# Token-major keys by VectorE in 32x32 blocks, state times queries in four quarters of TensorE, and y in two half banks: one change to a kernel of gated linear attention and two expert layers

## The chip, the cores and the metric

The kernel runs on one core of a Trainium2 chip. Its engines are named as in the profile: PE is TensorE's matmuls, PEld its weight loads, DVE is VectorE, ACT is ScalarE, POOL is GpSimd and SP is SyncE, whose queue issues all DMAs here. The metric is the device time of one execution in microseconds (us), as the median of several runs.

## The reference

Inputs q, k, v and alpha are float32 of 4 batches, 8 heads, 768 tokens and 48 features a head. The weights are 384x2048 and 2048x384, twice.

```python
for t in range(S):
    state = alpha[:, :, t, :, None] * state + einsum('bhd,bhe->bhde', k[:, :, t], v[:, :, t])
    y[:, :, t] = einsum('bhd,bhde->bhe', q[:, :, t], state)
x = y as [3072 tokens, 384]
h = x @ w_in;  sp = log1p(exp(h));  x = (h * tanh(sp)) @ w_out        # first layer
h = max(x @ w_in2, 0);              x = (h * h) @ w_out2              # second layer
```

## The kernel before

**Attention** is worked in 24 chunks of 128 tokens, six for each batch. Heads lie in four pairs: the features of a pair's first head are on partitions 0 to 47 and of its second on 64 to 111, and for each pair there are 128 columns of tokens. For a chunk s, in the order of the work:

- `att_scan`, `att_decay` and `att_scale` on DVE make the decayed keys `kk` (one buffer) and queries `qq` (two) by running products of alpha. `qq_ready` tells that both are there.
- `att_keys` on PE turns the keys to token-major with four 128x128 transposes into `bank_t`, and ACT copies that to `kk_tok` (`att_kk_tok`).
- `att_scores` on PE multiplies keys and queries into `bank_a` (first heads) and `bank_b` (second heads): the two halves of the rows work side by side. It waits until y of the chunk before has been read out of the two banks (`y_ready`). `att_mask` on DVE masks both banks into `score`, and `att_keep` scales the old state to `kept`.
- `att_values` on PE first adds kept state times queries (L346, left out for the first chunk of a batch, here called fresh) and then score times values (L352), into the same banks. ACT copies y out of `bank_a` and DVE out of `bank_b`, 48 partitions x 512 columns each (L456, L604).
- `att_state` on PE makes the state's increment from `kk_tok` and values (L366), in `up_ps[1]`, and DVE adds it to `kept` (L598, `state_ready`).
- SP moves y to the layer's layout (`move_y`), and `att_x` on ACT and DVE splits it into a high and a low part, `x_hi` and `x_lo`.

**The layers** run in 13 token tiles (seven for the first layer, six for the second) of 16 iterations each. The first two tiles are 256 tokens wide (iterations 0 to 31), the others 512. An iteration `it` is `up(it)`, nine matmuls into `up_ps[it % 2]`, and, three iterations later, `down(it)`, nine matmuls into `acc_ps`. Between them ACT applies the gate twice (h and `g_hi`) and DVE subtracts (`split_g`, `g_lo`, L621). `h` has two slots, so the gate of an iteration waits for the `split_g` two iterations earlier. In iterations 0 to 16 DVE also splits the weights (`split_weights`, L637): two in each of 1 to 7, one in each of 8 to 16.

**The order** is written out by hand. `chunk_at(it, step)` says which chunk's step falls on an iteration. From chunk 3 on, scores of chunk s stand at iteration 4s-6 and values of s at 4s-2, so each fourth iteration of PE holds: up, values(s), state(s), keys(s+1), scores(s+1), down. Before the change `SCAN` (scan and decay) is at 4s-9 and `SCALE` at 4s-8. Chunks 0 to 2 (`EARLY`) come before the iterations. Each engine works strictly through its own list. In an iteration, DVE's order is `split_g(it-1)`, y and state of a chunk, keep and mask of the next, scan, scale, split weights, decay, x.

Lines around the change:

```python
pe.wait_ge(qq_ready, s + 1)          # att_keys
wait(pe, state_ready, before(s))
wait(pe, kktok_ready, before(s))
...
wait(pe, y_ready[half], before(s))   # att_scores
```

Of the kernel before, what the change touches and what calls it, by code (L numbers as in the profile page):

```python
# [10 lines left out]
P = 128  # L11
BATCH, HEADS, SEQ, HD = 4, 8, 768, 48
DM = HEADS * HD
FF = 2048
# [20 lines left out]
Q = 16  # L35
MOVES = 4
IT2 = N1 * MT
LAST = (N1 + N2) * MT
# [10 lines left out]

SCAN, SCALE, SCORES, VALUES, INPUT = -3, -2, 0, 4, 8  # L50

# [7 lines left out]
def build(nc, q, k, v, alpha, w1_in, w1_out, w2_in, w2_out, out):  # L59
    mid = nc.dram_tensor("mid_dram", [N2, P, KD, TILE], F32, kind="Internal").ap()  # L60
    with ExitStack() as ctx:
# [46 lines left out]
        class Room:  # L108

            def __init__(self, banks, inc, kk, qq):
                self.a, self.b, self.t = (self.pairs(b[:, :]) for b in banks)
                self.kk_flat, self.qq_flat = kk, qq
                self.kk, self.qq = self.pairs(kk), self.pairs(qq)
                self.inc = inc[:, 0:PAIRS * HD].rearrange("p (a e) -> p a e", a=PAIRS)

            @staticmethod
            def pairs(x):
# [7 lines left out]
                 Room(banks, bank_t, kk[:, :], qq[:, 0, :]))  # L127
        rooms = [Room(banks, up_ps[1], kk[:, :], qq[:, i, :]) for i in range(2)]

        def room_of(s):  # L130
            return early[s] if s < EARLY else rooms[s % 2]

        def before(s):

            return (0, 0, 1)[s] if s < EARLY else s

        def queries_before(s):
# [19 lines left out]
            sem("score_done"), sem("kkT_done"), sem("kktok_ready"), sem("scorea_ready"), sem("scoreb_ready"))  # L157
        kept_ready, y_done, inc_done, state_ready = (
            sem("kept_ready"), sem("y_done"), sem("inc_done"), sem("state_ready"))
        y_ready = [sem(f"y_ready{i}") for i in range(2)]  # L160
        xhi_ready, xlo_ready = sem("xhi_ready"), sem("xlo_ready")
# [40 lines left out]
        def _(sp):  # L202
# [10 lines left out]
            def move_y(s):  # L213


                wait(sp, xlo_ready, s - 1)
                for half in range(2):
                    sp.wait_ge(y_ready[half], s + 1)
                    rows = slice(half * HP, half * HP + HD)
                    sp.dma_start(x_new[half * HD:(half + 1) * HD, s % 2, :, :],  # L220
                                 y[rows, s % 2, 0:KD * P]).then_inc(y_moved[s % 2], Q)
                    to = 2 * HD + half * HD // 3
                    sp.dma_start(x_new[to:to + HD // 3, s % 2, :, :],
                                 y[rows, s % 2, KD * P:W]).then_inc(y_moved[s % 2], Q)
# [91 lines left out]
        def _(pe):  # L316
            def att_keys(s):
                room = room_of(s)
                pe.wait_ge(qq_ready, s + 1)
                wait(pe, state_ready, before(s))  # L320
                wait(pe, kktok_ready, before(s))
                for p in range(PAIRS):
                    last = pe.transpose(room.t[:, p, :], room.kk[:, p, :], ident[:, :])  # L323
                last.then_inc(kkT_done, 1)

            def att_scores(s):
                room = room_of(s)
                pe.wait_ge(qq_ready, s + 1)
                for half in range(2):
                    wait(pe, y_ready[half], before(s))  # L330
                for p in range(PAIRS):
                    for row, bank in ((0, room.a), (HP, room.b)):
                        last = pe.matmul(bank[:, p, :], room.kk[row:row + HD, p, :],  # L333
                                         room.qq[row:row + HD, p, :], start=True, stop=True)
                last.then_inc(score_done, 1)

            def att_values(s):

                room, slot, fresh = room_of(s), s % 2, s % CPB == 0
                pe.wait_ge(scorea_ready, s + 1)  # L340
                pe.wait_ge(scoreb_ready, s + 1)
                if not fresh:
                    pe.wait_ge(kept_ready, s + 1)
                    for p in range(PAIRS):
                        for row, bank in ((0, room.a), (HP, room.b)):
                            pe.matmul(bank[row:row + HD, p, :], kept[row:row + HD, p, :], room.qq[row:row + HD, p, :],  # L346
                                      start=(p == 0), stop=False, skip_group_check=True)
                pe.wait_ge(v_loaded[slot], loads(s) * Q)
                for p in range(PAIRS):
                    for half, bank in ((0, room.a), (1, room.b)):  # L350
                        col = (2 * p + half) * HD
                        last = pe.matmul(bank[half * HP:half * HP + HD, p, :], v_in[:, slot, col:col + HD],  # L352
                                         score[:, half, p, :], start=(fresh and p == 0), stop=(p == PAIRS - 1),
                                         skip_group_check=True)
                last.then_inc(y_done, 1)

            def att_state(s, it=None):
                room, slot = room_of(s), s % 2
                pe.wait_ge(kktok_ready, s + 1)
                if it is not None:  # L360

                    pe.wait_ge(ghi_ready, it)
                for p in range(PAIRS):
                    for half in range(2):
                        col, row = (2 * p + half) * HD, half * HP
                        last = pe.matmul(room.inc[row:row + HP, p, :], kk_tok[:, p, row:row + HP],  # L366
                                         v_in[:, slot, col:col + HD], start=True, stop=True)
                last.then_inc(inc_done, 1)

            def up(it):  # L370
# [4 lines left out]
                else:  # L375
                    pe.wait_ge(h_ready, it - 1)
                if (s := chunk_at(it - 1, VALUES)) is not None:
                    pe.wait_ge(state_ready, s + 1)
                if n in (0, N1):
# [36 lines left out]
            for it in range(LAST):  # L416
# [6 lines left out]
                if (s := chunk_at(it, VALUES)) is not None:  # L423
                    att_values(s)
                    att_state(s, it)
                if (s := chunk_at(it, SCORES)) is not None:
                    att_keys(s)
                    att_scores(s)
# [6 lines left out]
        def _(act):  # L435
# [14 lines left out]

            def att_y(s, half):
                room, slot = room_of(s), s % 2
                rows, bank = slice(half * HP, half * HP + HD), (room.a, room.b)[half]
                act.wait_ge(y_done, s + 1)
                wait(act, y_moved[slot], s // 2 * MOVES * Q)
                act.activation(room.pairs(y[rows, slot, :]), bank[rows, :, :], ACT.Copy).then_inc(y_ready[half], 1)  # L456

# [58 lines left out]
            for it in range(LAST):  # L516
# [9 lines left out]
                if (s := chunk_at(it, VALUES)) is not None:  # L526
                    att_y(s, 0)
                if (s := chunk_at(it, SCORES)) is not None:
                    att_kk_tok(s)
                if it < 8:  # L530
# [15 lines left out]
        def _(dve):  # L546
            def att_scan(s):
                room, slot = room_of(s), s % 2
                dve.wait_ge(a_loaded[slot], loads(s) * Q)
                wait(dve, score_done, before(s))  # L550
                dve.tensor_tensor_scan(room.kk_flat[:, ::-1], a_in[:, slot, 1:W + 1][:, ::-1],  # L551
                                       g_first[:, :, :].rearrange("p a t -> p (a t)")[:, ::-1], 0.0,
# [7 lines left out]
            def att_decay(s):  # L560
                room, slot = room_of(s), s % 2
                dve.wait_ge(inv_ready, s + 1)
                wait(dve, y_done, queries_before(s))
                dve.tensor_tensor_scan(room.qq_flat, a_in[:, slot, 0:W], f_first[:, :, :].rearrange("p a t -> p (a t)"),
                                       0.0, ALU.mult, ALU.add).then_inc(f_scanned, 1)

            def att_scale(s):
# [6 lines left out]
                dve.tensor_tensor(room.qq_flat, q_in[:, slot, :], room.qq_flat, ALU.mult).then_inc(qq_ready, 1)  # L574

            def att_keep(s):
                wait(dve, state_ready, s)
                wait(dve, y_done, s)
                if s % CPB == 0:
# [7 lines left out]
            def att_mask(s):  # L587
                room = room_of(s)
                dve.wait_ge(score_done, s + 1)
                wait(dve, y_done, s)  # L590
                keep = causal[:, :].rearrange("p (a t) -> p a t", a=1).to_broadcast([P, PAIRS, P])
# [8 lines left out]
            def att_y(s):  # L600
                slot, rows = s % 2, slice(HP, HP + HD)
                dve.wait_ge(y_done, s + 1)
                wait(dve, y_moved[slot], s // 2 * MOVES * Q)
                dve.tensor_copy(Room.pairs(y[rows, slot, :]), room_of(s).b[rows, :, :]).then_inc(y_ready[1], 1)  # L604

# [59 lines left out]
            for it in range(LAST):  # L665
# [8 lines left out]
                if (s := chunk_at(it, SCORES)) is not None:  # L674
                    att_keep(s)
                    att_mask(s)
                if (s := chunk_at(it, SCAN)) is not None:
                    att_scan(s)
# [79 lines left out]
```

## Time and profile before

| | |
|---|---|
| time, median of 3 runs | 924.76 us (923.4 to 925.3) |
| the profiled execution's own time | 923.48 us |
| its span, first to last instruction | 921.8 us |
| granted TensorE clock, mean | 1.000 |
| PE busy | 895.1 us, 97% |
| PEld busy | 752.0 us, 82% |
| DVE busy | 401.4 us, 44% (60% to 90% in the first four slices of 40) |
| ACT busy | 302.5 us, 33% |

Busy times are sums over the span. The wait that ends last in a stage is read from that stage's own stretch of the trace.

### The profile page before, as it was taken

To read this page: it belongs to the slowest core of one execution; us is meant where nothing else is said; L and a number is where in the kernel's file an instruction comes from. 1 tells how busy PE (TensorE), PEld (TensorE's weight loads), DVE (VectorE), ACT (ScalarE), POOL (GpSimd) and SP (SyncE) were. 2 spreads that over 40 slices of the span, in tenths; PEclk is the share of its full clock that TensorE was granted. 3 is DMA by queue.
4 is the path that set the end of the run, shared out by engine and by line. 5 is a ranking of instruction groups with operands and counts; after the bars stand their busy time and mean duration, and the time that the engine had idled before them with its cause. 6 is when DMAs were issued, how large, how long until landed. Compare 5 with 4: busy or idle time off the path is not lost.

```text
span 921.8 us, 13293 instructions
## 1 busy us (share of the span) xinstructions
PE 895.1 (97%) x5340; PEld 752.0 (82%) x5340; DVE 401.4 (44%) x690; ACT 302.5 (33%) x595; POOL 2.0 (0%) x11
## 2 busy tenths in 40 slices
PE   7999999999999999999999999999999999999998
PEld 6988987777777777778888888888888888888887
DVE  7976655444444444442224345433333333343322
ACT  3643232223223332232243343332322322322322
POOL 0000000000000000000000000000000000000000
PEclk9999999999999999999999999999999999999999
DMA  7843222112211211010341120010010200000000
GB/s 229 295 125 112 80 82 79 52 52 95 76 54 52 87 52 52 21 58 11 118 137 52 52 86 0 1 69 1 34 36 0 69 1 1 35 0 1 35 1 34
DMA packets 34318, 55.97 MB, mean 61 GB/s; under 512 B 3921, under 2 KB 22609, under 8 KB 34257
## 3 DMA queue, kind: packets, MB, share of 16 engines
q1 hardware_dynamic: 34256, 55.13, 18.6%
q8 instruction: 42, 0.69, 0.3%
q14 instruction: 20, 0.16, 0.1%
HBM read 40.96 MB, written 9.44 MB: 55 GB/s over the span
## 4 chain that ended last, share of the span: by engine, by line
PE 94%; issue 2%; DVE 2%; DMA 1%; SPq 0%; ACT 0%; DVEq 0%
PE acc_ps L401 43%; PE up_ps L383 14%; PE up_ps L384 14%; PE up_ps L385 14%; PE bank_a L333 2%; PE bank_a L352 2%; PE bank_a L346 2%; PE bank_t L323 1%; PE up_ps L366 1%; DVE kk L551 0%; DVE win_lo L637 0%; DMA att_in<-alpha 0%; DMA x_new<-y 0%; DVE score L593 0%; DVE qq L574 0%
## 5 line engine op out<-in xcount | busy, mean ns | idle before, releaser
L401 PE MATMUL acc_ps<-g_hi,wout_hi 128*128 128x512 f32 (+1 forms) x624 | 235.2, 377 | 0.6 <-DVE wout_lo L637 0.6
L383 PE MATMUL up_ps<-x_hi,win_hi 128*128 128x512 f32 (+1 forms) x624 | 232.8, 373 | 0.2 <-DVE x_lo L609 0.2
L401 PE MATMUL acc_ps<-g_hi,wout_lo 128*128 128x512 f32 (+1 forms) x624 | 232.7, 373 | 0.0
L384 PE MATMUL up_ps<-x_lo,win_hi 128*128 128x512 f32 (+1 forms) x624 | 232.6, 373 | 0.0
L401 PE MATMUL acc_ps<-g_lo,wout_hi 128*128 128x512 f32 (+1 forms) x624 | 232.6, 373 | 0.0
L385 PE MATMUL up_ps<-x_hi,win_lo 128*128 128x512 f32 (+1 forms) x624 | 232.5, 373 | 0.0
L621 DVE TENSOR_TENSOR g_lo<-h,g_hi 128x512 fp32r<-128x512 f32 (+1 forms) x208 | 134.1, 645 | 109.0 <-ACT g_hi L471 108.9
L615 DVE TENSOR_TENSOR h<-h 128x512 f32<-128x512 f32 x96 | 66.4, 692 | 243.4 <-ACT h L476 243.4
L469 ACT ACTIVATE h<-up_ps 128x512 f32<-128x512 f32 (+1 forms) x112 | 60.1, 537 | 270.7 <-PE up_ps L385 267.7
L476 ACT ACTIVATE h<-up_ps 128x512 f32<-128x512 f32 x96 | 57.4, 598 | 262.9 <-PE up_ps L385 262.9
L401 PEld LDWEIGHTS acc_ps<-g_hi,wout_hi 128*128 128x128 f32 x624 | 117.4, 188 | 23.8 <-DVE wout_lo L637 1.0
L383 PEld LDWEIGHTS up_ps<-x_hi,win_hi 128*128 128x128 f32 x624 | 117.5, 188 | 20.8 <-DVE x_lo L609 0.3
L401 PEld LDWEIGHTS acc_ps<-g_hi,wout_lo 128*128 128x128 f32 x624 | 117.4, 188 | 20.8
L385 PEld LDWEIGHTS up_ps<-x_hi,win_lo 128*128 128x128 f32 x624 | 117.6, 188 | 20.6
L384 PEld LDWEIGHTS up_ps<-x_lo,win_hi 128*128 128x128 f32 x624 | 117.6, 188 | 20.5
L401 PEld LDWEIGHTS acc_ps<-g_lo,wout_hi 128*128 128x128 f32 x624 | 117.5, 188 | 20.2
L481 ACT ACTIVATE g_hi<-h 128x512 fp32r<-128x512 f32 x96 | 59.9, 624 | 0.2 <-DVE h L615 0.2
L471 ACT ACTIVATE g_hi<-up_ps 128x512 fp32r<-128x512 f32 (+1 forms) x112 | 59.6, 532 | 0.0
L604 DVE COPY y<-bank_b 48x512 f32<-48x512 f32 x21 | 14.6, 694 | 75.3 <-PE bank_b L352 75.3
L637 DVE TENSOR_TENSOR win_lo<-stage,win_hi 128x384 fp32r<-128x384 f32 x32 | 17.3, 555 | 42.1 <-ACT win_hi L444 42.0
L323 PE MATMUL bank_t<-ident,kk 128*128 128x128 f32 x92 | 14.5, 280 | 15.9 <-issue 15.6
L551 DVE TENSOR_TENSOR_SCAN kk<-att_in,g_first 128x512 f32<-128x512 f32 x23 | 28.0, 1218 | 2.5 <-DMA att_in<-alpha 2.5
(75 smaller groups left out, 583.3 us busy)
## 6 DMA issues: line engine op xcount, KB each, us to landing
att_in<-alpha SPq DMA_DIRECT2D x24, 258.5 KB, 2.8
att_in<-k SPq DMA_DIRECT2D x24, 256.0 KB, 3.0
att_in<-q SPq DMA_DIRECT2D x24, 256.0 KB, 3.5
stage<-w_in SPq DMA_DIRECT2D x16, 384.0 KB, 5.5
stage<-w_out SPq DMA_DIRECT2D x16, 384.0 KB, 3.8
att_in<-v SPq DMA_DIRECT2D x24, 192.0 KB, 2.6
att_in<-mid_dram SPq DMA_DIRECT2D x6, 768.0 KB, 5.7
mid_dram<-res SPq DMA_DIRECT2D x5, 768.0 KB, 4.0
```

The lines of the kernel that those rows point to most:

```text
L323: last = pe.transpose(room.t[:, p, :], room.kk[:, p, :], ident[:, :])
L383: pe.matmul(bank, win_hi[:, c, w], x_hi[:, c, cols], start=(c == 0), stop=False)
L384: pe.matmul(bank, win_hi[:, c, w], x_lo[:, c, cols], start=False, stop=False)
L385: last = pe.matmul(bank, win_lo[:, c, w], x_hi[:, c, cols], start=False, stop=(c == KD - 1))
L401: last = pe.matmul(acc_ps[c][:, wide], a, b, start=(m == 0 and i == 0), stop=(m == MT - 1 and i == 2))
L469: act.activation(h[:, it % HSLOT, wide], up_ps[it % 2][:, wide], ACT.Mish).then_inc(h_ready, 1)
L471: act.activation(g_hi[:, it % GSLOT, wide], up_ps[it % 2][:, wide], ACT.Mish).then_inc(ghi_ready, 1)
L476: act.activation(h[:, it % HSLOT, :], up_ps[it % 2][:, :], ACT.Relu).then_inc(h_ready, 1)
L481: act.activation(g_hi[:, it % GSLOT, :], h[:, it % HSLOT, :], ACT.Copy).then_inc(ghi_ready, 1)
L551: dve.tensor_tensor_scan(room.kk_flat[:, ::-1], a_in[:, slot, 1:W + 1][:, ::-1], g_first[:, :, :].rearrange("p a t -> p (a t)")[:, ::-1], 0.0,
L615: dve.tensor_tensor(hs, hs, hs, ALU.mult).then_inc(squared, 1)
L621: dve.tensor_tensor(g_lo[:, it % GSLOT, wide], h[:, it % HSLOT, wide], g_hi[:, it % GSLOT, wide].bitcast(F32), ALU.subtract).then_inc(glo_ ...
```

## The change

Seven things change.

1. From chunk 3 on the keys are turned token-major on DVE (`att_tokens`): 16 transposes of 32 partitions, each over all four pairs (4 x 32 columns), from `kk` straight into `kk_tok`. PE's four transposes, their bank and ACT's copy are gone for these chunks. The step stands one iteration after the scores, after `split_g`, y, state, keep and mask of its iteration in DVE's list.
2. `kk` is thus read longer: `att_scan` also waits for `kktok_ready` of the chunk before, and scan, decay and scale come one iteration later (4s-8 and 4s-7).
3. y of a chunk lies in 256 columns of two banks: pairs 0 and 2 in `bank_a`, 1 and 3 in `bank_b`. In odd pairs the two heads change places between partitions 0 and 64, and the rows of `w_in` are reordered to match, outside the device.
4. State times queries so uses four quarters of the array: rows 0 or 64 with output partitions 0 or 64.
5. The values' matmuls go even pairs first, with `y_done` for each half. ACT copies the even half, DVE the odd one (112 partitions x 256 columns each).
6. The state's increment goes to `bank_t` instead of `up_ps[1]`. `att_state` no longer waits for the gate, `up` no longer for the state. `att_state` waits for the state of the chunk before.
7. `move_y` waits for both halves of y before its four DMAs.

```diff
-SCAN, SCALE, SCORES, VALUES, INPUT = -3, -2, 0, 4, 8
+SCAN, SCALE, SCORES, TOKENS, VALUES, INPUT = -2, -1, 0, 1, 4, 8
...
+                self.y = [b[:, 0:W // 2].rearrange("p (a t) -> p a t", a=PAIRS // 2) for b in banks[:2]]
...
-        rooms = [Room(banks, up_ps[1], kk[:, :], qq[:, i, :]) for i in range(2)]
+        rooms = [Room(banks, bank_t, kk[:, :], qq[:, i, :]) for i in range(2)]
...
+                for odd in range(2):
+                    sp.wait_ge(y_ready[odd], s + 1)
                 for half in range(2):
-                    sp.wait_ge(y_ready[half], s + 1)
...
+                def place(p, half):
+                    row = (half + p) % 2 * HP
+                    return room.y[p % 2][row:row + HD, p // 2, :]
...
-                        for row, bank in ((0, room.a), (HP, room.b)):
-                            pe.matmul(bank[row:row + HD, p, :], kept[row:row + HD, p, :], room.qq[row:row + HD, p, :],
-                                      start=(p == 0), stop=False, skip_group_check=True)
+                        for row in (0, HP):
+                            pe.matmul(place(p, row // HP), kept[row:row + HD, p, :], room.qq[row:row + HD, p, :],
+                                      start=(p < 2), stop=False, skip_group_check=True)
...
-                last.then_inc(y_done, 1)
-
-            def att_state(s, it=None):
+                for odd in range(2):
+                    for p in range(odd, PAIRS, 2):
+                        for half in range(2):
+                            col = (2 * p + half) * HD
+                            last = pe.matmul(place(p, half), v_in[:, slot, col:col + HD], score[:, half, p, :],
+                                             start=(fresh and p < 2), stop=(p >= 2), skip_group_check=True)
+                    last.then_inc(y_done[odd], 1)
+
+            def att_state(s):
                 pe.wait_ge(kktok_ready, s + 1)
-                if it is not None:
-
-                    pe.wait_ge(ghi_ready, it)
+
+                wait(pe, state_ready, before(s))
...
-                if (s := chunk_at(it - 1, VALUES)) is not None:
-                    pe.wait_ge(state_ready, s + 1)
...
-                    att_keys(s)
                     att_scores(s)
...
-                if (s := chunk_at(it, SCORES)) is not None:
-                    att_kk_tok(s)
...
                 wait(dve, score_done, before(s))
+                wait(dve, kktok_ready, before(s))
...
+            def att_tokens(s):
+
+                wait(dve, inc_done, s)
+                dve.wait_ge(kk_ready, s + 1)
+                for i in range(P // BLK):
+                    for j in range(P // BLK):
+                        feats, toks = slice(i * BLK, (i + 1) * BLK), slice(j * BLK, (j + 1) * BLK)
+                        last = dve.transpose(kk_tok[toks, :, feats], room_of(s).kk[feats, :, toks])
+                last.then_inc(kktok_ready, 1)
...
-                dve.tensor_copy(Room.pairs(y[rows, slot, :]), room_of(s).b[rows, :, :]).then_inc(y_ready[1], 1)
+                dve.tensor_copy(y_pairs(s, 1), room_of(s).y[1][0:HP + HD, :, :]).then_inc(y_ready[1], 1)
...
+                if (s := chunk_at(it, TOKENS)) is not None:
+                    att_tokens(s)
```

## Rows read from the trace of the kernel before

**Rows 1.** The page: chain that ended last by engine, and the granted clock in slices.

```profile
PEclk9999999999999999999999999999999999999999
...
PE 94%; issue 2%; DVE 2%; DMA 1%; SPq 0%; ACT 0%; DVEq 0%
```

**Rows 2.** The chain in order of time (start us, us): first down after scores.

```profile
38.59 1.27 PE acc_ps L401 x9
...
79.96 1.26 PE acc_ps L401 x9
92.74 1.26 PE acc_ps L401 x9
...
120.31 1.26 PE acc_ps L401 x9
137.05 1.26 PE acc_ps L401 x9
...
199.61 2.27 PE acc_ps L401 x9
...
221.13 2.27 PE acc_ps L401 x9
```

**Rows 3.** Timeline of PE, one fourth iteration at full width (start us, us, instruction).

```profile
237.61 0.31 PE L346 MATMUL bank_a<-qq,kept 48*48 48x128 f32 x1
237.62 0.31 PE L346 MATMUL bank_b<-qq,kept 48*48 48x128 f32 x1
237.76 0.27 PE L346 MATMUL bank_a<-qq,kept 48*48 48x128 f32 x1
...
237.87 0.27 PE L346 MATMUL bank_a<-qq,kept 48*48 48x128 f32 x1
...
238.62 0.31 PE L352 MATMUL bank_a<-score,att_in 128*48 128x128 f32 x1
...
239.53 0.62 PE L366 MATMUL up_ps<-att_in,kk_tok 128*64 128x48 f32 x16
240.93 0.63 PE L323 MATMUL bank_t<-ident,kk 128*128 128x128 f32 x4 [0.78 <-issue]
241.49 0.37 PE L333 MATMUL bank_a<-qq,kk 48*128 48x128 f32 x1
```

**Rows 4.** Timeline of DVE, the same iteration.

```profile
239.75 0.69 DVE L604 COPY y<-bank_b 48x512 f32<-48x512 f32 x1 [4.29 <-PE bank_b L352]
240.47 0.36 DVE L598 TENSOR_TENSOR state<-up_ps,kept 128x192 f32<-128x192 f32 x1
...
242.70 0.69 DVE L592 TENSOR_TENSOR score<-bank_a,causal 128x512 f32<-128x512 f32 x1 [1.48 <-PE bank_b L333]
```

**Rows 5.** Groups by line and shape: one operation of DVE at two widths.

```profile
L621 DVE TENSOR_TENSOR g_lo<-h,g_hi 128x512 fp32r<-128x512 f32 x176 | 120.9, 687 | 106.6 <-ACT g_hi L471 106.5
...
L621 DVE TENSOR_TENSOR g_lo<-h,g_hi 128x256 fp32r<-128x256 f32 x32 | 13.2, 415 | 2.4 <-ACT g_hi L471 2.4
```

**Rows 6.** Timeline of DVE at 256 columns, after the weights: mask to the split behind scale.

```profile
92.78 0.69 DVE L592 TENSOR_TENSOR score<-bank_a,causal 128x512 f32<-128x512 f32 x1 [1.48 <-PE bank_b L333]
93.39 0.68 DVE L593 TENSOR_TENSOR score<-bank_b,causal 128x512 f32<-128x512 f32 x1
...
94.46 0.42 DVE L621 TENSOR_TENSOR g_lo<-h,g_hi 128x256 fp32r<-128x256 f32 x1
94.79 1.22 DVE L551 TENSOR_TENSOR_SCAN kk<-att_in,g_first 128x512 f32<-128x512 f32 x1
...
98.92 0.42 DVE L621 TENSOR_TENSOR g_lo<-h,g_hi 128x256 fp32r<-128x256 f32 x1
```

**Rows 7.** Timeline of PE where chunk 3 enters.

```profile
36.84 0.65 PE L323 MATMUL bank_t<-ident,kk 128*128 128x128 f32 x4 [0.25 <-DVE qq L574]
```

**Rows 8.** Timeline of DVE in the same stretch.

```profile
36.70 0.55 DVE L637 TENSOR_TENSOR win_lo<-stage,win_hi 128x384 fp32r<-128x384 f32 x1
37.17 0.55 DVE L637 TENSOR_TENSOR wout_lo<-stage,wout_hi 128x384 fp32r<-128x384 f32 x1
```

More of the change, by code:

```diff
@@ L36 @@
 MOVES = 4
+BLK = 32
 IT2 = N1 * MT
@@ L127, in build, with y_pairs @@
                  Room(banks, bank_t, kk[:, :], qq[:, 0, :]))
-        rooms = [Room(banks, up_ps[1], kk[:, :], qq[:, i, :]) for i in range(2)]
+        rooms = [Room(banks, bank_t, kk[:, :], qq[:, i, :]) for i in range(2)]
         def room_of(s):
             return early[s] if s < EARLY else rooms[s % 2]
+        def y_pairs(s, odd):
+            return y[0:HP + HD, s % 2, :].rearrange("p (a o t) -> p a o t", o=2, t=P)[:, :, odd, :]
         def before(s):
@@ L157, in build @@
             sem("score_done"), sem("kkT_done"), sem("kktok_ready"), sem("scorea_ready"), sem("scoreb_ready"))
-        kept_ready, y_done, inc_done, state_ready = (
-            sem("kept_ready"), sem("y_done"), sem("inc_done"), sem("state_ready"))
-        y_ready = [sem(f"y_ready{i}") for i in range(2)]
+        kept_ready, inc_done, state_ready = sem("kept_ready"), sem("inc_done"), sem("state_ready")
+        y_done, y_ready = ([sem(f"y_{x}{i}") for i in range(2)] for x in ("done", "ready"))
         xhi_ready, xlo_ready = sem("xhi_ready"), sem("xlo_ready")
@@ L319, in att_keys @@
                 pe.wait_ge(qq_ready, s + 1)
+                wait(pe, kktok_ready, before(s))
                 wait(pe, state_ready, before(s))
-                wait(pe, kktok_ready, before(s))
                 for p in range(PAIRS):
@@ L328, in att_scores @@
                 pe.wait_ge(qq_ready, s + 1)
-                for half in range(2):
-                    wait(pe, y_ready[half], before(s))
+                for odd in range(2):
+                    wait(pe, y_ready[odd], before(s))
                 for p in range(PAIRS):
@@ L344, in att_values @@
                     for p in range(PAIRS):
-                        for row, bank in ((0, room.a), (HP, room.b)):
-                            pe.matmul(bank[row:row + HD, p, :], kept[row:row + HD, p, :], room.qq[row:row + HD, p, :],
-                                      start=(p == 0), stop=False, skip_group_check=True)
+                        for row in (0, HP):
+                            pe.matmul(place(p, row // HP), kept[row:row + HD, p, :], room.qq[row:row + HD, p, :],
+                                      start=(p < 2), stop=False, skip_group_check=True)
                 pe.wait_ge(v_loaded[slot], loads(s) * Q)
[L349 to L354, printed above, removed]
-                last.then_inc(y_done, 1)
-            def att_state(s, it=None):
+                for odd in range(2):
+                    for p in range(odd, PAIRS, 2):
[5 more added lines that the diff above has]
+            def att_state(s):
                 room, slot = room_of(s), s % 2
                 pe.wait_ge(kktok_ready, s + 1)
-                if it is not None:
-                    pe.wait_ge(ghi_ready, it)
+                wait(pe, state_ready, before(s))
                 for p in range(PAIRS):
@@ L424, in _ @@
                     att_values(s)
-                    att_state(s, it)
+                    att_state(s)
                 if (s := chunk_at(it, SCORES)) is not None:
-                    att_keys(s)
                     att_scores(s)
@@ L449, in att_kk_tok, with att_y @@
                 act.activation(kk_tok[:, :, :], room_of(s).t, ACT.Copy).then_inc(kktok_ready, 1)
[L451 to L456, printed above, removed]
+            def att_y(s, odd):
+                act.wait_ge(y_done[odd], s + 1)
+                wait(act, y_moved[s % 2], s // 2 * MOVES * Q)
+                act.activation(y_pairs(s, odd), room_of(s).y[odd][0:HP + HD, :, :], ACT.Copy).then_inc(y_ready[odd], 1)
             def att_x(s):
@@ L562, in att_decay @@
                 dve.wait_ge(inv_ready, s + 1)
-                wait(dve, y_done, queries_before(s))
+                wait(dve, y_done[1], queries_before(s))
                 dve.tensor_tensor_scan(room.qq_flat, a_in[:, slot, 0:W], f_first[:, :, :].rearrange("p a t -> p (a t)"),
@@ L574, in att_scale @@
                 dve.tensor_tensor(room.qq_flat, q_in[:, slot, :], room.qq_flat, ALU.mult).then_inc(qq_ready, 1)
+            def att_tokens(s):
[6 more added lines that the diff above has]
+                last.then_inc(kktok_ready, 1)
             def att_keep(s):
                 wait(dve, state_ready, s)
-                wait(dve, y_done, s)
+                wait(dve, y_done[1], s)
                 if s % CPB == 0:
@@ L589, in att_mask @@
                 dve.wait_ge(score_done, s + 1)
-                wait(dve, y_done, s)
+                wait(dve, y_done[1], s)
                 keep = causal[:, :].rearrange("p (a t) -> p a t", a=1).to_broadcast([P, PAIRS, P])
@@ L600, in att_y @@
             def att_y(s):
-                slot, rows = s % 2, slice(HP, HP + HD)
-                dve.wait_ge(y_done, s + 1)
-                wait(dve, y_moved[slot], s // 2 * MOVES * Q)
-                dve.tensor_copy(Room.pairs(y[rows, slot, :]), room_of(s).b[rows, :, :]).then_inc(y_ready[1], 1)
+                dve.wait_ge(y_done[1], s + 1)
+                wait(dve, y_moved[s % 2], s // 2 * MOVES * Q)
+                dve.tensor_copy(y_pairs(s, 1), room_of(s).y[1][0:HP + HD, :, :]).then_inc(y_ready[1], 1)
             def att_x(s):
@@ L741, in by_place @@
     def by_place(w):
-        heads = w.reshape(HEADS, HD, FF)
+        heads = w.reshape(HEADS, HD, FF)[[0, 1, 3, 2, 4, 5, 7, 6]]
         whole = heads[:2 * KD].reshape(KD, 2 * HD, FF)
```

## The prediction, made before the change was run

> **What bounds the kernel now.** I read the page first: 94% of the chain that ended last is PE, at the full granted clock in every slice [rows 1]. So an edit counts by what it takes from PE's list, unless it makes another engine late for PE. Next I read the chain in order of time at the first down matmul after each chunk's scores. Two such marks bound a period of four iterations and one chunk. At full width a period takes 221.13 - 199.61 = 21.52 us. At 256 columns the three periods from 38.59 to 79.96 and the two from 92.74 to 120.31 take 13.79 each; the one between them, with a fresh chunk, takes 12.78; the one into full width 16.74 [rows 2].
>
> PE's timeline then shows what one chunk costs inside its fourth iteration [rows 3]. State times queries takes 1.01 us, from 237.61 to 238.62: eight steps, each of two matmuls that start 0.01 us apart, 0.11 us from step to step (0.15 after the first). Values take 0.91. From their end at 239.53 to the scores at 241.49 it is 1.96 us, of which the state's matmuls fill some 0.4 (their record of 0.62 less its pipelined end), the four transposes 0.56 (240.93 to 241.49) and the rest is waiting, 0.78 by the row. DVE's timeline names what is waited for [rows 4]: y until 240.44, then the state's add until 240.83, and the transposes start 0.10 later. `att_keys` waits for `state_ready`.
>
> Last I looked at DVE. At full width it is idle for 4.29 us before y [rows 4]. At 256 columns it runs without a gap from the mask at 92.78 to the split at 98.92 [rows 6]. The two widths have different limits and get different sums.
>
> **State times queries in quarters.** Two row halves with one output half each run side by side today. The change gives four pairings of rows and output partitions. If all four run side by side, eight steps become four: 4 x 0.108 = 0.43 us less for each chunk that isn't fresh. Below: 0, if they go in pairs still. No row shows four at once; the nearest is L366, 16 matmuls within 0.62 us [rows 3], which shows that PE can issue them fast enough. I take 0.43.
>
> The Trainium skill (TensorEngine Tiling (Array Packing), Gotcha 1: PSUM Pressure) says that different row tiles cannot use the same PSUM bank at once, and in the changed kernel both row halves write both banks. In this trace each row half has its own bank, so nothing here tests it; by that rule the sum would be that of the pairs below.
>
> **Keys off PE, half of y, no wait for state.** From the end of values to the scores only the state's matmuls and y are left. y_done to a copy's start is 0.22 (239.53 to 239.75). DVE's copy has 256 columns in place of 512: 0.69 less 256 x 1.06 ns is 0.42. (1.06 ns a column: (687 - 415) / 256 [rows 5].) With 0.10 from DVE to PE the scores start 0.74 after the values, and the state's 0.4 lie inside. So 1.96 becomes 0.75: 1.21 us less for each chunk. The new last wait is y. ACT's half comes from the even pairs, done half a values stage earlier, and is hidden.
>
> At full width a period thus loses 1.64, or 1.21 where the values are those of a fresh chunk. From the mark at 120.31 on there are 14 periods, values of chunks 9 to 22, two of them fresh (12, 18), and the values of 23 with 0.43: 12 x 1.64 + 2 x 1.21 + 0.43 = 22.5 us, if DVE keeps up.
>
> **The transposes on DVE.** No such operation is in the trace. By the two widths [rows 5] an operation of 128 columns lasts 0.415 - 128 x 1.06 ns = 0.28 us. Two like operations start 0.61 apart although each lasts 0.69, a gain of 0.08 (92.78, 93.39 [rows 6]). But the state's add, on partition 0 after a copy on partition 64, starts 0.72 after it, 0.03 behind its end [rows 4]. Each transpose writes other partitions than the one before it, so I take the second spacing: 0.31 each, 4.95 us for a chunk. Below: 0.20 each, 3.2. Above: the rate of the scan, 1.22 us for 512 [rows 6], the slowest here: 0.14 fixed and 0.31 make 0.45, with 0.03 0.48, 7.7 a chunk.
>
> The Trainium skill (VectorE: DVE Perf Modes, Two Vector instructions with no wait between them) has a rule for this: an instruction whose start quadrant differs from the last one's is held until all before it have finished. The row of the state's add agrees with it, and by it the 3.2 would be out. That page's table of the three transpose paths (its section The three transpose paths) gives 311 ns for one of 128x128 in bf16; as an estimate from that, 0.34 each and 5.4 a chunk, the forecast would be 910.2.
>
> **What waits behind the transposes.** Behind them in DVE's list stand the next `split_g`, scan, decay, scale, and then y of the chunk and so the next scores. From a scores' start to the next one the DVE chain is: 1.21 to the mask (241.49 to 242.70 [rows 3, 4]); mask to the split behind scale 6.14 (92.78 to 98.92 [rows 6]); the transposes T; two more splits of 0.33 (94.46 to 94.79); y 0.42 and the 0.10. Sum 8.53 + T.
>
> At full width four splits cost 0.28 more each, so some 9.7 + 4.95 = 14.6 against 19.88 on PE: hidden, and hidden up to T of about 10. The period into full width has two wide splits: 14.1 against 16.74 - 1.64 = 15.10, hidden too. At 256 columns PE needs 13.79 - 1.64 = 12.15 and DVE 13.48. DVE becomes the bound there:
> - The last two narrow periods: 13.48 for 13.79, -0.31 each.
> - The fresh one: 13.48 for 12.78, +0.70.
> - The three before it also hold split weights, 0.47 each (36.70 to 37.17 [rows 8]): six, four and three of them, and the first two no x (0.47, an operation of the same width). 15.83, 14.89 and 14.89 for 13.79: +2.04, +1.10, +1.10.
> - Chunk 3's entry: PE already waits there for `qq` [rows 7]. Scan and scale come an iteration later, behind two more weights (0.94) and a split (0.33), and the keys' 0.56 is gone: +0.7.
>
> Narrow part: +5.0. The three chunks before the iterations keep PE's transposes; their first up matmul is released by DVE's x (on which nothing of this lies): 0. SP's four y DMAs wait for the later half, in a stretch with iterations to spare before x is used: 0. The loads, freed by `qq_ready`, come an iteration later and are used seven iterations after that: 0. ACT loses a copy and half of y, and is not on the chain: 0.
>
> **Sum.** -22.5 + 5.0 = -17.5. The profiled execution took 923.48 us (span 921.8 and 1.7 around it), so 906.0 by it; the median of the runs, 924.76, is 1.28 above, so **907.3**.
>
> **The rivals.**
> - *Quarters in pairs.* The row halves collide in a bank, or two pairings that share rows take turns. The 12 wide periods and the last values lose their 0.43: 12 x 0.43 + 0.43 = 5.6 less gain, 913. For it: only two at once are ever seen in L346. Against: values run two output halves on all rows and scores two row halves, so both splits work by themselves.
> - *Transposes overlap.* 0.20 each, T 3.2, chain 11.7: narrow periods are PE's again except where weights are split. The entry +0.7, then +0.3, -0.65, -0.65, -1.05, -1.64, -1.64: -4.6 in place of +5.0, 897.7. Against: the row of the state's add.
> - *Transposes are moderately slow*, 0.35 to 0.45 each: six narrow periods get longer by 16 times the excess over 0.31, 911 to 921.
> - *No net change.* At 0.48 each T is 7.7: 6 x 2.7 more in the narrow periods and 1.6 in the one into full width, where the chain is then 16.7: +17.8, so 925. From about 0.47 on, what the wide part gives is lost in the narrow one.
> - *Slower: DVE bounds the narrow tiles by more than the wide ones give back.* If a float32 block needs two passes, 0.28 + 0.28 + 0.03 = 0.59 and T is 9.4: 6 x 4.5 and 3.3 more, 937. For it: no row shows the operation. Against: every elementwise float32 row of DVE runs near one column in 1.06 ns, and only the scan is slower.
>
> **Chances and range.** My forecast 0.54 (its own range 902 to 911), pairs 0.14, overlap 0.12, moderately slow 0.06, no change 0.05, slower 0.09. Runs of this kernel differ by about 0.2%, so that is the bound of "same": faster 0.86, same 0.05, slower 0.09. The range takes in the first four cases up to 919 and leaves out the last two and the slow end of the moderate one: 897 to 919.
>
> **What would show it.** In the changed kernel's profile: L346's successor with four matmuls starting within some 0.03 us and 0.6 us from its first to the first values matmul; scores about 0.75 us after the values end, released by DVE's y; full-width periods of 19.9 us; transposes 0.31 apart. At 256 columns DVE without a gap from mask to y, periods of 13.5, and PE waiting for `qq`, y or `g_lo`. PE then idles for 2 us at a time, longer than anything in this trace behind the start, so its granted clock there is not known from rows; DVE would hide a short fall of it. Wrong would be: transposes far from 0.31, quarters in pairs, or a wide period above 20.5 because some wait other than y ends last there.

## The result, and the profile after

The change takes the median from 924.77 to 911.72 us (four runs, 910.26 to 914.7), a ratio of 0.9865 [0.9837, 0.9893]: 13.05 us faster. The forecast was 907.3, so the direction and the range (897 to 919) hold, and the gain is 4.5 us smaller than forecast. In the profiled execution the span falls from 921.8 to 909.1, by 12.7 where 17.5 was forecast.

The page of the changed kernel shows the first difference: a clock slice below full, and DVE on the chain with 9% where it had 2% [rows 1]. The last line is the new operation, with its mean of 302 ns.

```profile
PEclk9899999999999999999999999999999999999999
...
PE 86%; DVE 9%; issue 3%; DMA 1%; SPq 1%; ACT 0%; DVEq 0%
...
L593 DVE STREAM_TRANSPOSE kk_tok<-kk 32x128 f32<-32x128 f32 x336 | 101.5, 302 | 4.3
```

The marks of [rows 2], first down matmul after the scores. In the narrow tiles they are no longer on the chain, so they are read from PE's timeline:

```profile
42.23 0.58 PE L415 MATMUL acc_ps<-g_hi,wout_hi 128*128 128x256 f32 x1
...
58.15 0.39 PE L415 MATMUL acc_ps<-g_hi,wout_hi 128*128 128x256 f32 x1
...
88.11 0.39 PE L415 MATMUL acc_ps<-g_hi,wout_hi 128*128 128x256 f32 x1
...
102.03 0.58 PE L415 MATMUL acc_ps<-g_hi,wout_hi 128*128 128x256 f32 x1
...
115.68 0.38 PE L415 MATMUL acc_ps<-g_hi,wout_hi 128*128 128x256 f32 x1
```

From 129 us on the chain has them again (it starts a mark 0.07 later than the timeline, here as in the kernel before):

```profile
129.40 1.27 PE acc_ps L415 x9
...
144.56 1.27 PE acc_ps L415 x9
...
202.79 2.28 PE acc_ps L415 x9
...
222.74 2.27 PE acc_ps L415 x9
```

Three stretches, each against the kernel before. The forecast's shares are those of its sum.

| stretch | forecast | measured | worked out |
|---|---|---|---|
| to the first mark | +0.7 | +3.7 | 42.23 against 38.52 (38.59 in [rows 2] less 0.07) |
| seven narrow periods | +2.7 | +3.8 | 144.56 - 42.30 = 102.26 against 98.46 |
| from the first wide mark on | -20.9 | -20.2 | 909.1 - 144.56 against 921.8 - 137.05 |
| sum | -17.5 | -12.7 | |

So the wide part gives what it was to give, and most of the miss lies before 45 us, with a smaller part in the narrow periods.

**At full width.** PE's timeline, the same place as [rows 3]:

```profile
219.28 0.32 PE L363 MATMUL bank_a<-qq,kept 48*48 48x128 f32 x2
219.30 0.32 PE L363 MATMUL bank_b<-qq,kept 48*48 48x128 f32 x2
...
219.87 0.64 PE L370 MATMUL bank_a<-score,att_in 128*48 128x128 f32 x8
220.34 0.61 PE L370 MATMUL bank_b<-score,att_in 128*48 128x128 f32 x8
220.78 0.62 PE L382 MATMUL bank_t<-att_in,kk_tok 128*64 128x48 f32 x16
221.57 0.34 PE L343 MATMUL bank_a<-qq,kk 48*128 48x128 f32 x1 [0.17 <-DVE y L623]
```

Four matmuls start within 0.02 us, and state times queries takes 219.87 - 219.28 = 0.59 where it took 1.01. From the end of the values (220.78) to the scores it is 0.79, where it was 1.96 and 0.75 was forecast, and y is what ends it. The period is 222.74 - 202.79 = 19.95, forecast 19.88.

DVE's timeline of the same iteration, answering to [rows 4]:

```profile
221.00 0.42 DVE L623 COPY y<-bank_b 112x256 f32<-112x256 f32 x1 [3.88 <-PE bank_b L370]
221.45 0.36 DVE L618 TENSOR_TENSOR state<-bank_t,kept 128x192 f32<-128x192 f32 x1
...
225.04 5.04 DVE L593 STREAM_TRANSPOSE kk_tok<-kk 32x128 f32<-32x128 f32 x16
230.11 0.69 DVE L640 TENSOR_TENSOR g_lo<-h,g_hi 128x512 fp32r<-128x512 f32 x1
```

The copy lasts the 0.42 forecast. The 16 transposes take 230.11 - 225.04 = 5.07, 0.317 each from start to start, where 0.31 and 4.95 were forecast.

**Where chunk 3 enters.** The chain in order of time, whose last line is one matmul of the scores:

```profile
30.54 5.36 DMA stage<-w_in
35.93 0.53 ACT win_hi L457
...
37.43 1.22 DVE qq L574
...
39.48 0.69 DVE qq L584
...
40.81 0.21 PE bank_a L343
```

The split of the weights and the first matmul of the scores with what they wait for, from the timelines of DVE and PE:

```profile
36.49 0.56 DVE L656 TENSOR_TENSOR win_lo<-stage,win_hi 128x384 fp32r<-128x384 f32 x1 [1.61 <-ACT win_hi L457]
...
40.22 0.58 PE L343 MATMUL bank_a<-qq,kk 48*128 48x128 f32 x1 [4.49 <-DVE qq L584]
```

The same load and the scale in the kernel before, from the timelines of ACT and DVE:

```profile
35.72 0.53 ACT L444 ACTIVATE win_hi<-stage 128x384 fp32r<-128x384 f32 x1 [2.94 <-DMA stage<-w_in]
...
36.10 0.69 DVE L574 TENSOR_TENSOR qq<-att_in,qq 128x512 f32<-128x512 f32 x1
```

A load of weights lands at 35.9; DVE's split of it has waited 1.61 us by its row, and the decay and the scale of chunk 3 now stand behind that split. The queries are ready at 40.16 and not at 36.79. Then look at the step from one matmul of the scores to the next: 0.21 us, twice the 0.11 of the kernel before (37.64 to 37.75). The windows (stretch, length, busy time and count of PE, PEld, DVE, ACT, POOL, then the granted clock, DMA share, GB/s) say why:

```profile
38.00:40.00 2.00, 0.00 (x0) 0.00 (x0) 2.00 (x4) 1.18 (x4) 0.00 (x0) 0.99 1.05 402
40.00:46.00 6.00, 5.78 (x33) 5.55 (x34) 5.32 (x14) 0.54 (x2) 0.00 (x0) 0.50 0.81 286
...
100.00:105.00 5.00, 4.34 (x30) 4.15 (x31) 3.97 (x11) 0.08 (x1) 0.00 (x0) 0.66 0.63 199
```

PE has been idle for 4.49 us, and its granted clock is 0.50 (the level of 1.2 GHz) for the six that follow. It falls once more between 100 and 105 us, behind a gap of 2.20 in the fresh period:

```profile
100.66 0.34 PE L343 MATMUL bank_a<-qq,kk 48*128 48x128 f32 x1 [2.20 <-DVE y L623]
```

### The profile page after: what moved, and what is told of

It is laid out like the page before. It is cut to its first block, busy times and chain, and to the rows that moved or that the text cites. A ratio compares the mean times of both kernels' runs of the same rounds, so it can differ in the third digit from the quotient of the medians.

```text
span 909.1 us, 13403 instructions
## 1 busy us (share of the span) xinstructions
PE 879.9 (97%) x5256; PEld 739.8 (81%) x5256; DVE 493.3 (54%) x1026; ACT 283.9 (31%) x574; POOL 2.1 (0%) x11
## 4 chain that ended last, share of the span: by engine, by line
PE 86%; DVE 9%; issue 3%; DMA 1%; SPq 1%; ACT 0%; DVEq 0%
PE acc_ps L415 40%; PE up_ps L397 13%; PE up_ps L398 13%; PE up_ps L399 13%; DVE kk_tok L593 3%; PE bank_a L343 2%; DVE kk L561 1%; PE bank_a L370 1%; DVE y L623 1%; PE bank_b L370 1%; PE bank_a L363 1%; DVE score L613 1%; PE bank_b L343 1%; DVE g_lo L640 1%; DMA stage<-w_in 1%
## 5 line engine op out<-in xcount | busy, mean ns | idle before, releaser
L415 PEld LDWEIGHTS acc_ps<-g_lo,wout_hi 128*128 128x128 f32 x624 | 118.5, 190 | 20.2
L593 DVE STREAM_TRANSPOSE kk_tok<-kk 32x128 f32<-32x128 f32 x336 | 101.5, 302 | 4.3
L343 PE MATMUL bank_a<-qq,kk 48*128 48x128 f32 x184 | 27.1, 290 | 18.1 <-DVE y L623 11.1
L343 PEld LDWEIGHTS bank_a<-qq,kk 48*128 48x128 f32 x184 | 23.1, 194 | 20.5 <-DVE qq L584 11.7
```

The source lines that it names most:

```text
L415: last = pe.matmul(acc_ps[c][:, wide], a, b, start=(m == 0 and i == 0), stop=(m == MT - 1 and i == 2))
L593: last = dve.transpose(kk_tok[toks, :, feats], room_of(s).kk[feats, :, toks])
```

## The experiments

Ratios are to the kernel before on the same chip. "The first up" is PE's first matmul of the layers, at 24.3 us in both kernels.

### Chunk 3's scan and scale where they were

```diff
 def chunk_at(it, step):
+    if step in (SCAN, SCALE):
+        s, rest = divmod(it - step + 7, 4)
+        if rest == 0 and s == EARLY:
+            return s
+        s, rest = divmod(it - step + 6, 4)
+        return s if rest == 0 and EARLY < s < CHUNKS else None
```

> Only chunk 3's scan, decay and scale go back one iteration, to where they were before the change; chunk 3 has no transposes in front of it, so nothing stands in the way. Theory (the entry is lost because decay and scale now stand behind a weight split whose load lands late): qq of chunk 3 is ready near 36.8 us in place of 40.2, PE's wait of 4.5 us there is gone and its clock stays up; the mask starts near 39.6 in place of 42.35, and everything behind it comes 2.8 us earlier: span 906.3 in place of 909.1. Rival (DVE has the same work either way, so the order does not matter, and what is lost is only the slow clock of PE): at most 1 us, 908 or more.

Measured: 910.74 us, 0.9857 [0.9842, 0.9873], span 910.1. DVE's scale, and PE's first mark, from their timelines:

```profile
37.20 0.68 DVE L590 TENSOR_TENSOR qq<-att_in,qq 128x512 f32<-128x512 f32 x1
```

```profile
39.03 0.38 PE L421 MATMUL acc_ps<-g_hi,wout_hi 128*128 128x256 f32 x1
```

The weights land later still in this execution (ACT's split of them at 37.01), and it holds nothing: the scale is done at 37.88, PE waits 0.24 for it, and the first mark is at 39.03 in place of 42.23, though the first up is 0.88 later. From the first up that is 13.79, less even than the 14.21 of the kernel before: the whole entry loss is gone at its place. Some of it comes back at once, since DVE bounds this stretch. Two more rows of PE's timeline:

```profile
49.24 0.39 PE L421 MATMUL acc_ps<-g_hi,wout_hi 128*128 128x256 f32 x1 [3.48 <-DVE wout_lo L662]
55.33 0.34 PE L349 MATMUL bank_a<-qq,kk 48*128 48x128 f32 x1 [1.63 <-DVE y L629]
```

PE waits 3.48 for a weight split that stands behind the transposes, and the next chunk's scores come at 55.33, in the changed kernel at 57.06. From the first up that is 30.09 in place of 32.70, so the edit carries 2.6 us into the narrow periods. The total is that of the changed kernel nonetheless, within the intervals. Windows of this execution show half-clock stretches that the changed kernel doesn't have:

```profile
22.00:24.00 2.00, 2.00 (x26) 1.62 (x20) 2.00 (x5) 1.07 (x3) 0.00 (x0) 0.50 0.90 286
...
98.00:106.00 8.00, 7.06 (x41) 6.87 (x42) 6.24 (x19) 1.01 (x3) 0.00 (x0) 0.57 0.47 150
...
128.00:133.00 5.00, 5.00 (x38) 4.88 (x37) 4.23 (x12) 0.43 (x2) 0.00 (x0) 0.66 0.73 219
```

The clock is halved already at 22 us, in work that this edit doesn't touch, so that the first up comes at 25.24; and again at 98 and 128 us: the fresh period takes 14.56 (13.92 after the change), the next 14.25 (13.65) and the one into full width 16.65 (15.16). With the first up these are 3.6 us, more than the 2.6 won. Runs at one mean clock do not differ either: at 0.992 the span is 908.4 after the change and 908.0 to 909.2 with this edit. So the entry's cause is shown at its place, and that the total gains by mending it is not shown: 906.3 was expected, and the rival's 908 or more was measured.

### The weights' load ahead of the other loads

```diff
             load_weights(1, 1)
+            load_weights(0, 6)
             move_y(2)
             load_chunk(3)
             load_values(3)
-            load_weights(0, 6)
```

> The load of the weights of iteration 4 is issued in front of chunk 2's y and chunk 3's inputs, 4.5 us earlier; all else is the changed kernel. Theory (chunk 3's queries are late because this load lands at 35.9 in front of decay): DVE's wait of 1.61 for the high half of the weights is gone, qq of chunk 3 comes 1.6 earlier and PE's gap there is 2.9 in place of 4.5; everything behind is 1.6 earlier, up to 2.5 if PE's clock stays up: span 907. Rival (the two more weight splits and the split of g are all there is): qq where it is now, 909.

Measured: 912.22 us, 0.9875 [0.9858, 0.9891], span 910.3. DVE's timeline at the split that had waited 1.61, and PE's at the scores of chunk 3:

```profile
36.41 0.13 DVE L568 TENSOR_TENSOR total<-kk,att_in 128x4 f32<-128x4 f32 x1
36.47 0.55 DVE L656 TENSOR_TENSOR win_lo<-stage,win_hi 128x384 fp32r<-128x384 f32 x1
```

```profile
40.19 0.37 PE L343 MATMUL bank_a<-qq,kk 48*128 48x128 f32 x1 [2.81 <-DVE qq L584]
```

DVE doesn't wait, and PE's gap is 2.81 in place of 4.49. Here too the clock is halved from 20 to 26 us, the first up is 1.04 late (25.40), and the first mark comes at 41.96: 16.56 behind the first up, 1.31 sooner than after the change (42.23 - 24.36 = 17.87). So the load's wait accounts for some 1.3 of the entry between these two executions, and for nothing in the total: the edit missed the 907 that was expected. The size is rough. In the three other runs that keep the changed kernel's order here (row halves in pairs, transposes without a change of quadrant, wait for state) the split waits 1.76, 1.92 and 3.11 us, and the first mark comes 17.18, 17.60 and 18.67 behind the first up; 16.56 lies below all of them.

### Keys on PE while the tiles are narrow

The scores go first and the keys behind them, on PE, for chunks 3 to 8; scan and scale of these stand where they did before the change. From chunk 9 on it is the changed kernel.

```diff
+BY_DVE = 9
...
 def chunk_at(it, step):
+    if step in (SCAN, SCALE):
+        s, rest = divmod(it - step + 7, 4)
+        if rest == 0 and EARLY <= s < BY_DVE:
+            return s
+        s, rest = divmod(it - step + 6, 4)
+        return s if rest == 0 and BY_DVE <= s < CHUNKS else None
     s, rest = divmod(it - step + 6, 4)
-    return s if rest == 0 and EARLY <= s < CHUNKS else None
+    return s if rest == 0 and (BY_DVE if step == TOKENS else EARLY) <= s < CHUNKS else None
...
                     att_scores(s)
+                    if s < BY_DVE:
+                        att_keys(s)
...
+                if (s := chunk_at(it, SCORES)) is not None and s < BY_DVE:
+                    att_kk_tok(s)
```

> Chunks 3 to 8, whose scores stand in the 256-column tiles, get their keys turned by PE and copied by ACT as before the change, but behind the scores in PE's list; scan and scale of these chunks stand where they were. Chunks 9 on are those of the changed kernel. Theory (DVE's transposes bound the narrow tiles): narrow periods lose 0.43 for the quarters and 0.61 for the wait (1.96 less 0.79 and 0.56), 12.75 us, the fresh one 12.17; entry as before; the mark after the scores of chunk 9 near 114.4 in place of 129.4, span 894. Rival (narrow periods are held by the wait for y of DVE and not by the transposes): they stay above 13.4 and only the entry comes back, span 905.

Measured: 894.86 us, 0.9687 [0.967, 0.9704], span 892.6, clock 1.000. The page, and marks on the chain:

```profile
PE 94%; DVE 3%; issue 1%; DMA 1%; SPq 0%; ACT 0%; DVEq 0%
```

```profile
112.91 1.26 PE acc_ps L422 x9
...
128.06 1.26 PE acc_ps L422 x9
...
206.23 2.26 PE acc_ps L422 x9
...
226.16 2.26 PE acc_ps L422 x9
```

PE has 94% of the chain again and the wide period is the same 19.93, but the mark into full width stands at 128.06, where the changed kernel has 144.56: the 16.5 us between them are all that lies between the two spans (892.6 and 909.1). From mark to mark the first three narrow periods take 12.60, the fresh one 12.01. This is the fastest of all versions, 30 us ahead of the kernel before and 17 of the changed one.

### All keys on PE

The same edit with `BY_DVE = CHUNKS`, so that DVE turns no keys.

> All chunks have their keys turned by PE, behind the scores, and copied by ACT; the quarters, the half banks of y and the state's own bank stay. Against the kernel with PE's keys only while the tiles are narrow this puts four transposes, 0.41 us there, back in 14 full-width periods. Theory (DVE's transposes are hidden at full width and worth just PE's own): 5.7 more, span 898. Rival (with the transposes DVE delays something of PE at full width too): less than 5.7, 892 to 896. Rival (the keys' waits come back with them): 0.78 a chunk more, 909.

Measured: 901.52 us, 0.976 [0.9746, 0.9775], span 899.5. Two marks at full width on the chain:

```profile
209.80 2.08 PE acc_ps L422 x9
...
230.12 2.08 PE acc_ps L422 x9
```

A wide period takes 20.32, 0.38 more than with the transposes on DVE. So DVE's transposes are worth 0.38 for each wide chunk. The span is 6.9 us above that of the version before, where 5.7 was expected; 1.0 of it is the first up, which comes at 25.21 in place of 24.23, behind a half-clock stretch. Against that stand the 16.5 us that they, and the later scan and scale that go with them, cost in the narrow tiles: with none from chunk 3 on the kernel is 10 us faster than the changed one.

### The transposes without a change of quadrant

Each transpose reads the first 32 partitions, and four in a row write the same ones.

```diff
-                for i in range(P // BLK):
-                    for j in range(P // BLK):
-                        feats, toks = slice(i * BLK, (i + 1) * BLK), slice(j * BLK, (j + 1) * BLK)
-                        last = dve.transpose(kk_tok[toks, :, feats], room_of(s).kk[feats, :, toks])
+                for j in range(P // BLK):
+                    for i in range(P // BLK):
+                        cols, toks = slice(i * BLK, (i + 1) * BLK), slice(j * BLK, (j + 1) * BLK)
+                        last = dve.transpose(kk_tok[toks, :, cols], room_of(s).kk[0:BLK, :, cols])
```

> The 16 transposes of a chunk all read partitions 0 to 31 and four in a row write the same 32 partitions, so the tokens it makes are not the keys'; number and shape of operations are the same. Theory (a transpose starts only behind the end of the one before because its partitions differ): within four in a row the spacing falls to about 0.22 us, between fours it stays 0.31, 3.9 us a chunk in place of 5.04, narrow periods shorter by 1.1 down to PE's 12.2, span near 902. Rival (0.31 is the operation's own rate): 5.04 and 909.

Measured, in a single execution: 902.48 us, span 900.6. DVE's timeline:

```profile
216.56 3.56 DVE L593 STREAM_TRANSPOSE kk_tok<-kk 32x128 f32<-32x128 f32 x16
220.15 0.69 DVE L640 TENSOR_TENSOR g_lo<-h,g_hi 128x512 fp32r<-128x512 f32 x1
```

T falls from 5.07 to 3.59, on average 0.22 from start to start in place of 0.317. The single starts in the trace, which the row merges, are 0.19 apart within four in a row but for the first step (0.23), and 0.27 where the output changes its partitions; there each starts 0.01 behind the end of the one before, which lasts 0.26 here. 0.22 and 0.31 were forecast. In the narrow tiles a plain period falls from 13.65 to 12.2, by nearly all of T's 1.48, to the 12.15 that PE needs by the prediction; one with weights falls from 14.98 to 13.49. So there DVE's list is the period, as foreseen.

### The row halves in pairs

The heads don't change places, so that each row half writes its own output half: two quarters at a time. The rows of `w_in` keep their own order again, outside the device.

```diff
                 def place(p, half):
-                    row = (half + p) % 2 * HP
+                    row = half * HP
```

> Odd pairs' heads no longer change places, so state times queries has only two pairings of rows and output partitions (0 with 0, 64 with 64), both now into one bank at a time. Theory (four pairings at once are what halves the stage): L363 takes eight steps of 0.11 us again, 0.43 more in each of the 14 full-width places, narrow periods unchanged since DVE bounds them: span 915. Rival (row halves cannot use one bank at once): the two of a pair take turns, sixteen steps, 1.3 more each, span 926. Rival (the stage was shorter for another reason): 909.

Measured: 915.75 us, 0.992 [0.9898, 0.9941], span 914.0. PE's timeline at full width:

```profile
219.97 0.42 PE L363 MATMUL bank_a<-qq,kept 48*48 48x128 f32 x4
220.22 0.39 PE L363 MATMUL bank_b<-qq,kept 48*48 48x128 f32 x4
...
220.97 0.64 PE L370 MATMUL bank_a<-score,att_in 128*48 128x128 f32 x8
```

State times queries takes 1.00 again and the wide period 20.35: the quarters are worth 0.41 a chunk (forecast 0.43). The records group four matmuls at a time into one bank, a pair of them from each row half, and the stage is no longer than in the kernel before, where each half had a bank of its own.

### The wait for state back

```diff
                 for odd in range(2):
                     wait(pe, y_ready[odd], before(s))
+                wait(pe, state_ready, before(s))
```

> The scores wait for the state of the chunk before again, as the transposes did before the change; nothing else is touched. Theory (with y in half banks the state's add ends only 0.39 behind y's copy, 221.81 against 221.42 in the changed kernel's timeline): 0.39 more in each of the 14 full-width periods and about the same in six narrow ones, since the add is in DVE's chain there: span 917. Rival (the wait is worth what its row says before the change, 0.78 a chunk): 920 or more in the wide part alone. Rival (y's copy is the whole wait): 909.

Measured: 919.38 us, 0.9952 [0.9937, 0.9967], span 918.7. PE's timeline at the scores:

```profile
227.63 0.34 PE L344 MATMUL bank_a<-qq,kk 48*128 48x128 f32 x1 [0.55 <-DVE state L619]
```

The state's add ends the wait, and a wide period is 20.35, 0.40 longer than after the change (0.39 was forecast). The wait's absence is thus worth about as much as the quarters there. The span is 918.7 where 917 was expected: the first wide mark comes at 148.96 by PE's timeline in place of 144.49, and in that part the clock falls twice more, so what the wait costs in the narrow tiles isn't shown.

## Why the prediction was right, and where it was off

**Quarters, -0.43 a chunk: right.** 0.42 at their place, 0.41 in the period by the experiment in pairs. The Trainium skill (TensorEngine Tiling (Array Packing), Gotcha 1: PSUM Pressure) says that different row tiles cannot use one bank at the same time; here the measurement decides against it, for row halves that write different output partitions. All four quarters start within 0.02 us in two banks and the stage takes 0.59; by the rule two could go at a time, and it would have been the 1.00 of the pairs.

**Keys, y and state, -1.21 a chunk: right.** 1.96 became 0.79, and y ends the wait as foreseen. At full width the period fell by 1.57 (21.52 - 19.95), where 1.64 was forecast. Single experiments take 0.41 (quarters), 0.40 (state) and 0.38 (keys) from it; the remaining 0.4 would be y's halves and what the parts share, which no run here separates. The keys' experiment also keeps them behind the scores, not ahead as in the kernel before.

**Transposes, 0.31 each: right,** and for the reason given: 0.317 from start to start, and 0.22 once the quadrants mostly stay the same. That the sum came out so near is in part luck: an operation lasts 0.302, not 0.28, and the next starts some 0.015 behind its end, not 0.03. The Trainium skill's rule of the held instruction (VectorE: DVE Perf Modes, Two Vector instructions with no wait between them) agrees with both spacings. The rival with overlap needed 0.20 each, which only steps without a change of quadrant reach (0.19).

**DVE bounds the narrow tiles: right, a little short.** Forecast 15.83, 14.89 and 14.89 with weights, 13.48 for the fresh and the next two; measured 15.92, 14.98, 14.98, 13.92, 13.65, 13.65. Of the 1.1 us missing, T itself has 0.12 for each of six. The fresh period is 0.27 longer than the plain ones because of its half clock: in the runs with the row halves in pairs and with the load first the clock is 1.00 through that period, and it takes 13.64 and 13.65. So DVE didn't hide that fall. It did hide what was left of the first and of the second behind the scores: the periods from 42.23 and from 102.03 both begin at half clock and take 15.92 and 13.65.

**Chunk 3's entry, +0.7: this is the term that failed,** with +3.7. The step counted the moved operations' durations, 0.94 and 0.33, but not that the first of these splits waits for a load that lands at 35.9, for 1.61 us. It had been nobody's loss before, because scan, decay and scale stood ahead of it in DVE's list: by the trace before, ACT took that load at 35.72, and the queries were ready at 36.79. The sentence "The loads ... : 0" looked only at those freed by the change. The account: queries later by 40.16 - 36.79 = 3.37 (1.27 counted, 1.61 for the load, 0.29 because DVE's x waits 0.84 for ACT in place of 0.55, 0.20 in small gaps that I can't assign), scores at half clock 2.01 in place of 1.10, keys gone -0.58: 3.7. Scan and scale put back took all of it away at its place, and 2.6 were still won at the next chunk's scores; the load put first took 1.3. The size holds for this execution: from the first up to the first mark it is 17.87 against 14.21 before, and 17.18 to 18.67 in the three other runs with this order.

**The clock** was left open, and it is what the total couldn't be cleaned of. The changed kernel shows half-clock stretches behind PE's waits at the entry and in the narrow tiles, and both attempts to mend the entry show more of them. What one of them costs is seen at the scores, 0.9 us, and at the fresh period, 0.3. How much of the 4.5 us between forecast and median would come back at full clock, no run here settles, since no version had DVE's transposes in the narrow tiles and a clock of 1.000.

## What to carry to other kernels

Give each width of a pipeline its own sum: the transposes on DVE, hidden at full width and worth 0.38 a chunk there, cost 16.5 us where the tiles were half as wide (together with the later scan and scale, and with the clock that fell behind PE's waits), and using them only where PE's list is the longer one (894.86 us) beat both kernels. When a step is moved down an engine's list, look at what the instructions it now stands behind wait for, and not only at how long they last; a late load that cost nothing becomes the critical path. And when PE's waits grow to some microseconds, read the granted clock window by window before you add up.

## What was not expected of the hardware

The clock fell in some executions and not in others with the same work in front. PE is about half busy from 18 to 20 us in all nine profiles (0.98 to 1.13 of the 2.0 us, at clock 1.00). In four of them (scan and scale back, load first, keys all on PE, transposes in one quadrant) the clock is 0.50 at 22 to 24 us, and the first up comes at 25.2 to 25.4; in the five others it stays at 1.00, and the first up comes at 24.2 to 24.4. The changed kernel there:

```profile
22.00:24.00 2.00, 1.71 (x43) 1.41 (x32) 2.00 (x5) 1.69 (x5) 0.00 (x0) 1.00 0.95 311
```

Nor does the length of a gap decide alone. The gap in the fresh period, 2.20 to 2.48 us in the five profiles that have one, has a fall at its end or within 2 us of it in each; but a gap of 1.62 to 1.63 near 128 us has one in both attempts to mend the entry and none in the changed kernel, and with scan and scale put back the clock stayed at 1.00 behind a gap of 3.48 (49.24), all through the stretch from 38 to 56 us. The Trainium skill (TensorE: Matmul & The Clock Gate, Part 1: The HAM clock gate (the "warmup" mystery)) says that the gate follows how busy PE has lately been, and that the number of matmuls at the low level when a kernel starts differs from run to run. The profiles agree with the first in so far as falls come where PE has been idle or half busy, and they differ between executions as the second would have it; what decides which gap brings a fall, no run here shows. Runs of the kernel before show it as well: on one chip 921.3 us of span at clock 1.000, and 925.2 at 0.993.
